# Sums of the middle slices moved from GpSimd to VectorE, and layer two's activation moved ahead of the store

## What was changed

VectorE makes the four subtractions of every slice in both second products; GpSimd keeps the sums of the weights, of `x` in layer two, and the pooling. In layer two the Relu and the minimum and product are done in the first product, on `h_buf`, before the store, one place after the slice's `chunk_b`; the Relu writes a pair of new buffers `h_relu` in the space of `y_out`. The eight slices of the last block are still activated after the load.

```diff
+RAW2 = N1 - NP
+def swished_at(s, place):
+    n = (s * U + place - 1) // U * NP + CHUNKS[place - 1][1]
+    return n if CHUNKS[place - 1][0] == "b" and HALF1 <= n < RAW2 else 0
...
-ON_DVE = {1: (0, 1, 2, 3, 4, 5, 68, 69, 70, 71), 3: (0, 1, 2, 3)}
...
+        h_relu = at(REST + 86016, "h_relu", [P, 2, 4 * HB])
         y_out = at(REST + 86016, "y_out", [P, 2, 4, HB])
...
             def store_h(s, p):
                 n = s * NP + p
-                sp.wait_ge(xy_read, n + 1)
-                sp.wait_ge(h_done, n + 1)
+                if HALF1 <= n < RAW2:
+                    sp.wait_ge(h_swished, n - HALF1 + 1)
+                else:
+                    sp.wait_ge(xy_read, n + 1)
+                    sp.wait_ge(h_done, n + 1)
...
-            for n in range(HALF1):          # GpSimd
-                if not by_dve(n):
-                    sum_g(n)
...
-            for n in range(HALF1, N1):      # GpSimd
-                if not by_dve(n):
-                    sum_g(n)
...
             def activate(n):                # ScalarE
+                if HALF1 <= n < RAW2:
+                    return
...
             def round_g(n):
-                if by_dve(n):
-                    act.wait_ge(g_dve_summed, sums_before(n, True))
-                else:
-                    act.wait_ge(g_pool_summed, sums_before(n, False))
+                act.wait_ge(g_summed, 4 * (n + 1))
...
+            def relu_h(n):                  # ScalarE
+                m = n - HALF1
+                act.wait_ge(h_done, n + 1)
+                if m < 2:
+                    act.wait_ge(half_ready, 1)
+                    act.wait_ge(y_stored[m], 16 * NB)
+                else:
+                    act.wait_ge(h_swished, m - 1)
+                act.wait_ge(xy_read, n + 1)
+                nc.scalar.activation(h_relu[:, m % 2], h_buf[:, n % 3], ACT.Relu, bias=half[:], scale=1.0 / 6.0)\
+                    .then_inc(h_relued, 1)
...
                 for place, (kind, p) in enumerate(CHUNKS):
                     for e in events(s, place):
                         attend(e)
+                    if swished_at(s, place):
+                        relu_h(swished_at(s, place))
                     if kind == "a":
                         copy_p1(s, p)
...
+            def swish_h(n):                 # VectorE
+                m = n - HALF1
+                dve.wait_ge(h_relued, m + 1)
+                h = h_buf[:, n % 3]
+                nc.vector.scalar_tensor_tensor(h, h_relu[:, m % 2], 1.0, h, ALU.min, ALU.mult).then_inc(h_swished, 1)
...
             def prepare_g(n):
-                if n >= HALF1:
+                if n >= RAW2:
                     swish(n)
-                if by_dve(n):
-                    sum_g(n)
+                sum_g(n)
...
+                    if swished_at(s, place):
+                        swish_h(swished_at(s, place))
                     if kind == "a":
                         chain(s, p)
```

More of the change, by code:

```diff
@@ L146 @@
 DIRECT = [direct(t) for t in range(TILES)]
[L149 to L158, removed]
 def build(nc, q, k, v, w_in1, w_out1, w_in2, w_out2, out):
@@ L286, in build @@
         x_pool_summed = sem("x_pool_summed")
-        g_pool_summed = sem("g_pool_summed")
         v_summed = sem("v_summed")
@@ L317, in build @@
         g_active = sem("g_active")
+        h_relued = sem("h_relued")
         g_rounded = sem("g_rounded")
@@ L335, in build @@
         h_done = sem("h_done")
+        h_swished = sem("h_swished")
         g_swished = sem("g_swished")
-        g_dve_summed = sem("g_dve_summed")
+        g_summed = sem("g_summed")
         g_split = sem("g_split")
@@ L1066, in activate @@
                 else:
-                    if n == HALF1:
-                        act.wait_ge(half_ready, 1)
                     nc.scalar.activation(g_relu[slot(n)][:], raw, ACT.Relu, bias=half[:], scale=1.0 / 6.0).then_inc(g_active, 1)
             def round_g(n):
-                if by_dve(n):
-                    act.wait_ge(g_dve_summed, sums_before(n, True))
-                else:
-                    act.wait_ge(g_pool_summed, sums_before(n, False))
+                act.wait_ge(g_summed, 4 * (n + 1))
                 nc.scalar.activation(g_hi[slot(n)][:], g_raw[slot(n)][:], ACT.Copy).then_inc(g_rounded, 1)
@@ L1082, in begin_y @@
                     act.wait_ge(y_stored[g], 16 * ss)
+                if ss == NB:
+                    act.wait_ge(h_swished, RAW2 - HALF1)
                 nc.scalar.copy(y_out[:, g, 1], group_banks(ss, g)[0][:, :HB]).then_inc(y_begun, 1)
+            def relu_h(n):
[9 more added lines that the diff above has]
+                    .then_inc(h_relued, 1)
             def attend(e):
@@ L1296, in finish_h @@
                     .then_inc(h_done, 1)
+            def swish_h(n):
[3 more added lines that the diff above has]
+                nc.vector.scalar_tensor_tensor(h, h_relu[:, m % 2], 1.0, h, ALU.min, ALU.mult).then_inc(h_swished, 1)
             def swish(n):
-                dve.wait_ge(g_active, n + 1)
+                dve.wait_ge(g_active, HALF1 + n - RAW2 + 1)
                 raw = g_raw[slot(n)][:, 0:SUM3]
@@ L1304, in sum_g @@
             def sum_g(n):
-                before = sums_before(n, True) - 4
+                before = 4 * n
                 b11, b12, b21, b22, t3, t2, t4 = g_quarters(n)
@@ L1309, in sum_g @@
                     dve.wait_ge(g_active, n + 1)
-                else:
[L1311 to L1318, removed]
+                elif n < RAW2:
+                    dve.wait_ge(g_loaded[n % SLOTS], 16 * (n // SLOTS + 1))
+                else:
+                    dve.wait_ge(g_swished, n - RAW2 + 1)
+                nc.vector.tensor_tensor(t3, b22, b12, ALU.subtract).then_inc(g_summed, 1)
+                dve.wait_ge(g_summed, before + 1)
+                nc.vector.tensor_tensor(b12, b12, b11, ALU.subtract).then_inc(g_summed, 1)
+                dve.wait_ge(g_summed, before + 2)
+                nc.vector.tensor_tensor(t2, b22, b12, ALU.subtract).then_inc(g_summed, 1)
+                dve.wait_ge(g_summed, before + 3)
+                nc.vector.tensor_tensor(t4, b21, t2, ALU.subtract).then_inc(g_summed, 1)
             def prepare_g(n):
-                if n >= HALF1:
+                if n >= RAW2:
                     swish(n)
-                if by_dve(n):
-                    sum_g(n)
+                sum_g(n)
             def split_g(n):
```

## The computation

```python
x = _attn_ref(q, k, v)          # pooled attention, 8 x 8 heads x 576 x 64, to 4608 tokens x 512
h = x @ w_in                    # layer one: 512 -> 2048
g = h * (1.0 / (1.0 + np.exp(-h)))
x = g @ w_out                   # 2048 -> 512
h = x @ w_in                    # layer two: 512 -> 2048
relu6 = np.clip(h + 3.0, 0.0, 6.0)
g = h * relu6 / 6.0
return (g @ w_out).astype(np.float32)
```

## The kernel as it stood

| what | value |
|---|---|
| time, median of three (lowest, highest) | 1767.84 us (1765.91, 1768.91) |
| the profiled execution: its time, its span | 1768.25 us, 1766.4 us |
| busy over the span: TensorE, VectorE, ScalarE, GpSimd | 94%, 66%, 42%, 57% |
| the chain that ended last: TensorE, GpSimd, VectorE, ScalarE | 62%, 14%, 13%, 4% |
| largest single line of that chain | GpSimd, line 580, 5% |
| matmuls in 550 to 650 us (early second product, layer one) | 738 |
| matmuls in 900 to 950 us (from layer one to layer two) | 297 |
| matmuls in 1300 to 1400 us (early second product, layer two) | 625 |
| matmuls in 1400 to 1700 us | 2131 |
| matmuls in 1700 to 1766 us | 443 |

### Profiler output for the unedited kernel

The page is one execution under the profiler, slowest core; times in us unless marked ns, Lnnn a source line. Parts: engine busy times, 40 slices in busy tenths (PEclk is TensorE's granted clock), DMA queues, the critical chain, the costliest instruction groups (busy, mean ns, idle before and its releaser), DMA issues.

```text
span 1766.4 us, 33434 instructions
## 1 busy us (share of the span) xinstructions
PE 1660.5 (94%) x13953; PEld 1622.7 (92%) x13953; DVE 1162.1 (66%) x1457; ACT 740.5 (42%) x956; POOL 1006.5 (57%) x1019
## 2 busy tenths in 40 slices
PE   8889999999999899999996999999987988888888
PEld 8879899999998899999996999999987888888888
DVE  7766677667657765555587554444486777777776
ACT  4444343344334655555554222222244444445443
POOL 5845444442007798999967111111157888888885
PEclk7899999999999999999998999999989999999999
DMA  8436455554345244333353333333444333332332
GB/s 206 151 111 180 144 177 151 175 178 152 123 155 203 97 137 140 125 127 131 132 173 102 144 120 132 132 120 138 147 161 151 104 112 108 109 117 99 106 104 76
DMA packets 140311, 240.58 MB, mean 136 GB/s; under 512 B 49537, under 2 KB 75137, under 8 KB 140161
## 3 DMA queue, kind: packets, MB, share of 16 engines
q1 hardware_dynamic: 90416, 222.33, 37.4%
q10 hardware_dynamic: 49744, 16.13, 3.6%
HBM read 134.61 MB, written 103.81 MB: 135 GB/s over the span
## 4 chain that ended last, share of the span: by engine, by line
PE 62%; POOL 14%; DVE 13%; ACT 4%; issue 3%; DMA 3%; SPq 1%; POOLq 0%; DVEq 0%; ACTq 0%
POOL g_raw L580 5%; DVE g_lo L1329 4%; PE acc L670 4%; PE acc L671 4%; PE acc L672 4%; ACT g_hi L1076 4%; PE xy L670 4%; PE zw L670 3%; PE zw L671 3%; PE zw L672 3%; DVE g_raw L1302 3%; POOL g_raw L582 3%; PE att L670 3%; PE att L672 3%; PE att L671 3%
## 5 line engine op out<-in xcount | busy, mean ns | idle before, releaser
L1329 DVE TENSOR_TENSOR g_lo<-g_raw,g_hi 128x1792 fp32r<-128x1792 f32 x144 | 333.2, 2314 | 226.4 <-ACT g_hi L1076 226.3
L1076 ACT ACTIVATE g_hi<-g_raw 128x1792 fp32r<-128x1792 f32 x144 | 244.8, 1700 | 326.8 <-POOL g_raw L584 318.4
L584 POOL TENSOR_TENSOR g_raw<-g_raw 128x256 f32<-128x256 f32 x130 | 234.7, 1805 | 10.2
L592 POOL TENSOR_TENSOR kv_stage<-kv_stage 72x256 f32<-72x256 f32 x104 | 80.6, 775 | 163.8 <-DMA kv_stage<-in_v_dram 100.0
L580 POOL TENSOR_TENSOR g_raw<-g_raw 128x256 f32<-128x256 f32 x130 | 167.8, 1291 | 10.2
L562 POOL TENSOR_TENSOR x_sum<-x_raw 128x512 f32<-128x512 f32 x9 | 11.6, 1293 | 241.5 <-DMA x_raw<-first_layer_t 241.5
L548 POOL TENSOR_TENSOR w_raw<-w_raw 128x256 f32<-128x256 f32 x32 | 38.2, 1192 | 194.2 <-DMA w_raw<-in_moe_w_out_dram 167.7
L578 POOL TENSOR_TENSOR g_raw<-g_raw 128x256 f32<-128x256 f32 x130 | 98.6, 758 | 76.0 <-DVE g_raw L1302 57.9
L582 POOL TENSOR_TENSOR g_raw<-g_raw 128x256 f32<-128x256 f32 x130 | 130.0, 1000 | 10.2
L1302 DVE SCALAR_TENSOR_TENSOR g_raw<-g_relu,g_raw 128x1024 f32<-128x1024 f32 x72 | 114.6, 1592 | 7.2 <-ACT g_relu L1069 7.2
L747 PE MATMUL xy<-w_hi,g_hi 128*128 128x256 f32 x216 | 65.2, 302 | 50.7 <-DVE g_lo L1329 19.5
(11 more groups left out here) (249 smaller groups left out, 6857.0 us busy)
## 6 DMA issues: line engine op xcount, KB each, us to landing
hidden<-h_buf SPq DMA_DIRECT2D x144, 512.0 KB, 3.0
g_raw<-hidden SPq DMA_DIRECT2D x144, 512.0 KB, 3.4
first_layer_t<-y_out SPq DMA_DIRECT2D x18, 512.0 KB, 3.2
x_raw<-first_layer_t SPq DMA_DIRECT2D x9, 1024.0 KB, 6.2
out_dram<-y_out SPq DMA_DIRECT2D x18, 512.0 KB, 3.0
w_raw<-in_moe_w_in_dram SPq DMA_DIRECT2D x16, 512.0 KB, 6.3
w_raw<-in_moe_w_out_dram SPq DMA_DIRECT2D x16, 512.0 KB, 5.0
kv_stage<-in_v_dram SPq DMA_DIRECT2D x56, 144.0 KB
```

What stands on the lines that cost most here:

```text
L584: nc.gpsimd.tensor_tensor(t4, b21, t2, ALU.subtract).then_inc(g_pool_summed, 1)
L1076: nc.scalar.activation(g_hi[slot(n)][:], g_raw[slot(n)][:], ACT.Copy).then_inc(g_rounded, 1)
L1329: nc.vector.tensor_tensor(g_lo[slot(n)][:], g_raw[slot(n)][:], g_hi[slot(n)][:].bitcast(fp32), ALU.subtract)\
```

## Measured

New time over old: 0.958, so faster.

The kernel takes 1692.92 us (1691.19 to 1695.62), against 1767.32 us before in the same comparison: 0.958 of it, 95% interval 0.9564 to 0.9597, or 74.4 us less. That lies inside the stated range (1690 to 1728), near its fast end, and 15 us under the predicted 1708.

The account below looks back on a forecast made before the run. The prediction took a ring of waits between VectorE, GpSimd and the rounding to bound layer two's second product. Gains of 46, 10, 3 and 5 us, less a 4 us charge, made 60 us less: 1708 us, between 1690 and 1728.

Parts of the forecast that it names:

- the ring: Layer two's second product: split waits for rounding, rounding for GpSimd's sums, these for VectorE's activation behind a split; 5.88 us a slice.
- VectorE's load: In the second products after the change: 4.33 us a slice, perhaps 4.6 with waits, under TensorE's 5.01.
- the body of layer two's second product: 1400 to 1700 us: the 2131 matmuls need 254 us at TensorE's full pace, 46 us less.
- The start of that product: 1300 to 1400 us: 625 matmuls are 25 us short; 10 us given back, since the weights' sums and splits remain.
- The end: The end of the kernel gains about 3 us.
- Layer two's first product: It pays a Relu and 1.2 us of VectorE for each of 64 slices, delaying a queued chain; charged 4 us.
- Layer one with the passage to layer two: The two transitions of layer one gain some 5 us together.
- The way to a slower kernel: VectorE delays 64 first-product slices by about 1 us, exceeds 5.01 us in both second products; near 1790 us; slower at 0.03.

## Looking back

### Why the prediction was right, and where its sizes were off

**The main cause.** The gain comes from taking layer two's activation out of its second product. With the activation alone moved, and GpSimd still making the sums, the kernel took 1703.6 us against 1767.5, 64 of the change's 74 us, and in the body of that product the whole gain (44.9 us in either kernel). TensorE went there from 357 to 419 matmuls in 50 us.

**Why the activation cost so much there.** In the kernel before, GpSimd's sums, ScalarE's rounding, VectorE's split and VectorE's next activation closed a ring, a chain of waits that ends where it began, of 11.70 us for two slices, 5.85 us each, where TensorE needs 5.03. The prediction named this ring as the bound and the change as what cuts it, and it was there. But the ring was not the only thing that held the pace. When the activation was only queued a turn earlier, GpSimd's waits for it fell from 31.3 us in 39 slices to 2.3 in 40, and the kernel gained 8 us: GpSimd's sums, lengthened by VectorE's work beside them, grew from 4.95 to 5.51 us a slice and became the bound. When the activation was moved away and VectorE given operations of its kind on constant data, some 25 of the 64 us came back with no dependence at all, the sums growing from 4.65 to 5.13 us. Two limits stood close behind one another, the ring and GpSimd's sums beside a busy VectorE, and moving the activation relieves both. How the 64 us divide between them is not settled: the operations put in its place are longer in time than the activation (2.15 against 1.62 us) but have fewer elements (768 against 1024), in two pieces. The two limits also have one root, which the prediction counted for VectorE's split alone. The ring's turn holds sums of 2.42 and 1.61 us, a split of 2.46 and an activation of 1.69; with the times that these operations took while the other engine was idle (0.74, 2.02 and 1.22 us) the turn would be some 8.2 us, or 4.1 a slice, under TensorE's 5.03. This is an estimate, and no run tested it; by it, the ring held the pace only because VectorE and GpSimd lengthened one another's operations.

**The sums on VectorE.** The prediction did not separate the two parts of the change, and spoke of the ring as cut by both. The sums alone gave 32 us (1735.2): VectorE then had the split, the activation, the sums and the output adds, was busy 223 of 230 us, and needed 5.61 us a slice. Beside the moved activation the sums are worth only the last 10 us (1703.6 to 1692.9): 5.2 of it at the start of layer two's second product, where GpSimd, by the order of its program, no longer has to do the weights' sums before the slices', and some 4 at the start of layer one's second product. The profiles differ by 2 us more in the first 446 us, where the change has no part. So the parts overlap: 64 and 32 alone, 74 together.

**VectorE's load** was put at 4.33 us a slice from rows of another stretch, 2.01 for the split and 1.70 for the sums among it. It was 2.02 and 1.70, and VectorE was busy 194 of 230 us: under TensorE's pace, as said. The term that rests on this, 46 us for the body of layer two's second product, measured 44.9.

**The terms that were mis-sized**, together the 15 us by which the kernel was faster than forecast:

- The start of that product was 25 us short and was given 10 back, the rest being held back for the weights; it gained 19.1. The 11386th matmul came at 1377.9 instead of 1400 us. With the activation alone moved it already gained 13.9. That fits the ring's 0.82 us a slice taken from these slices too (15.8 slices, 13.0 us).
- The end was given 3 us and gained 8.7. That fits a ring that ran on to the last slices: 10.5 slices at 0.82 us a slice are 8.6. With the activation alone moved the end gained as much.
- Layer two's first product was charged 4 us, and cost 2.1. Of this 2.0 us fell at its start, between 950 and 1000 us, where TensorE waited 0.9 us for VectorE; the two other kernels with the activation moved lost 2.2 and 2.0 there, and the two without it gained 0.6 and 1.0. So the charge was real, at half its size and only at the start. Over the next 290 us it was 0.1: VectorE's busy time in 250 us rose from 120.9 to 179.7, as said, but the activation fills time in which VectorE was waiting.
- Layer one with the passage to layer two was given 5 us and gained 5.1, in part by luck. The start of its second product gained 3.9 us (2.7 with the sums alone on VectorE, and -0.3 to 0.4 in the three kernels where GpSimd keeps them); the passage gained nothing, and 1.3 us lie in the first 446 us, where kernels unchanged there differ by up to 4.9.

**The way to a slower kernel** that was named, VectorE late for the chain in the first product and over 5.03 us a slice in the second, did not come about. The second half of it is real, though: with the sums alone on VectorE, and the 1.22 us of the activation still in its queue there, VectorE was the bound at 5.61 us a slice.

### What to carry to other kernels

When a stretch falls short of its engine's pace, write out one turn of the chain of waits with its lengths; the operation to move is the one that stands in the loop and costs time on an engine that the loop needs twice, and it goes where that engine waits anyway. Before crediting an order of queues, look at what the freed wait will be filled with: here GpSimd's sums grew by three quarters of the wait that was freed. Try the parts of a change alone: here one part carried six sevenths of it, and each alone removed some of the same loss.

### What the runs showed of the hardware

In the kernel before, in layer two's second product, GpSimd's subtraction of 128x256 took 0.74 us with VectorE idle, and 1.60 to 2.42 us when it began during a VectorE operation with two inputs in SBUF, the on-chip memory; it then ended 0.60 us after that operation. VectorE's split took 2.02 us with GpSimd idle and, on average in a kernel, 2.27 to 2.42 beside its sums. The Trainium skill ("SBUF — State Buffer", section "Who interferes with whom") says that a VectorE instruction with two SBUF inputs contends with a GpSimd instruction that reads SBUF, that the ports they share are an exclusive lock, and that the order of issue decides which of the two is blocked; the trace agrees, with the sum's 0.60 us after VectorE's end.

What had not been expected is the size of it for a whole loop: four sums of 2.96 us in all (4 x 0.74) took 4.65, 4.95, 5.13 or 5.51 us, by what VectorE did beside them: splits alone, splits and activations in the ring, splits and the two added operations, splits and activations queued a turn earlier. A cost of GpSimd's sums taken from one arrangement did not hold in the next.
